# Rounding the cosine's argument on ScalarE, and one token block's transposes four rounds later, in a fused linear-attention, routing and expert kernel

## The chip, the cores and the metric

The kernel runs on one core of a Trainium2 chip. The metric is the device time of one execution in microseconds; the lower the better. The runs given for the kernel before are three: 988.22, 986.93 and 984.45 us, with a median of 986.93 us.

## What is computed

A gated linear attention over 4 x 8 heads of 768 steps gives 3072 token rows of 384 values. A router then gives every token to one of 8 experts, 384 tokens each. Each expert is a two-layer network with a relu. Behind it one shared network follows, whose activation is h times cos(h):

```
h = np.maximum(x[mask] @ w1[e], 0.0)      # 384 tokens, 384 -> 1024 -> 384
out[mask] = h @ w2[e]
h = x @ w_in                              # 3072 tokens, 384 -> 2048
g = h * np.cos(h)
return (g @ w_out)                        # 2048 -> 384
```

## The kernel before, in words

Attention and routing take the first third of the time and are not touched. The rest is one loop over the 8 experts, in which each engine runs its own program (`body` under `experts`) and the programs meet at semaphores. Each product is made three times from operands split into a high and a low part (`product`, L1159 to L1161): high times high, high times low, low times high. So ScalarE writes the high part of every activation, VectorE the low part, and the weights of the next expert are split too: ScalarE writes `w_hi` (L698) and GpSimd `w_lo` (L565), in six pieces of 1024 columns per expert.

An expert has two parts. In the first, 8 tiles of the relu layer are made and summed into `acc`. In the second, the shared network, 16 tiles of 128 hidden units are made: this is the loop `for s in range(M2 + ...)` of each engine, here "the rounds". In round s TensorE makes hidden tile s (nine matmuls, `produced`) and, from round 3 on, adds the second product of tile s-3 (nine matmuls, from `h_hi` and `h_lo`, waiting for `lo_done` of that tile). The last expert makes no next tokens and no next weights.

Between them a tile passes back and forth between ScalarE and VectorE, each of which takes its instructions strictly in the order written:

- ScalarE, round s: `h_hi` of tile s-2 (L677), the sine of tile s-1 (L681), `turn` of tile s (L687: h/2pi + 1/4 from PSUM), then in rounds 7 and 8 `x_hi` of the next expert's token block 1 and 2 (L647), then in rounds 4 to 9 one weight piece `w_hi` (L698).
- VectorE, round s: `h_lo` of tile s-2 (L975), `turn` times h for tile s-1 (L979, "the multiply"), then `whole` of tile s (L983: add and subtract a large constant, which rounds to the nearest integer) and `frac` of tile s (L985: turn - whole), then `x_lo` of a token block (L951).
- GpSimd: one `w_lo` piece (L565) as soon as ScalarE has written the `w_hi` piece.
- TensorE: the transposes of token block 1 of the next expert at the end of round 7, of block 2 at the end of round 8 (`turn_tokens`, L1154). Those of block 2 wait until VectorE has written `x_lo` of block 1, since both go through the same PSUM bank. (Block 0 is turned at the end of the first part.)

SyncE loads the next expert's weights once TensorE has used the old ones; GpSimd gathers the tokens of the expert after next once all three blocks are transposed, behind the scatters of the finished expert.

Of the kernel before, what the change touches and what calls it, by code (L numbers as in the profile page):

```python
# [8 lines left out]
ALU = mybir.AluOpType  # L9
# [4 lines left out]
def build(nc, q_dram, k_dram, v_dram, f_dram, wg_dram, w1_dram, w2_dram, win_dram, wout_dram, out_dram):  # L14

    P = 128
# [44 lines left out]
    EXPERT_PIECES = (COLS - COL_W1) // PIECE  # L61
    G = 3
    LAG1, LAG2 = 2, 3
    XT_AT = 6
    TWO_PI = 6.283185307179586
    TWO_PI_BELOW = 6.2831850
    ROUND = 1.5 * 2.0 ** 23
# [5 lines left out]
    with ctx:  # L73
        def sb(name, shape, dt=F32, where=ctx):
            return where.enter_context(nc.sbuf_tensor(name, shape, dt))
# [8 lines left out]
        w_raw_at = -(-nc.sbuf_base // 32) * 32  # L84
        w_raw = sb("w_raw", [P, COLS])
        quarter = sb("quarter", [P, 1])

        att = ExitStack()
        causal = sb("causal", [P, P], where=att)
# [484 lines left out]
        def _(act):  # L574
# [65 lines left out]
            rounds(act, (counts(0, COARSE), counts(1, PASSES)))  # L640


            act.wait_ge(quarter_set, 1)

            def tokens_hi(e, d):
                act.wait_ge(xt_turned, KD * e + d + 1)
                nc.scalar.copy(x_hi[:, d, :], xt_first[d] if isinstance(e, int) and e == 0 else xt_ps).then_inc(x_hi_done, 1)  # L647
# [13 lines left out]
            def body(e, first, last):  # L661
                for m in range(LAG1, M1):
                    relu_hi(e, m, first)
                for d in range(KD):
                    if d < KD - 1:
                        act.wait_ge(m_made, (KD - 1) * e + d + 1)
                    else:
                        act.wait_ge(consumed, e * MM + M1)
                    nc.scalar.copy(m_hi[:, d, :], acc[d]).then_inc(m_hi_done, 1)
                if not last:  # L670
                    tokens_hi(e + 1, 0)
                for s in range(M2 + 2):
                    if s >= 2:
                        m = M1 + s - 2
                        act.wait_ge(g_set, e * M2 + s - 1)
                        act.wait_ge(consumed, e * MM + m - G + 1)
                        nc.scalar.copy(h_hi[:, m % G, :], turn[:, m % G, :]).then_inc(hi_done, 1)  # L677
                    if 1 <= s <= M2:
                        m = M1 + s - 1
                        act.wait_ge(frac_set, e * M2 + s)  # L680
                        nc.scalar.activation(turn[:, m % G, :], turn[:, m % G, :], ACT.Sin, scale=TWO_PI_BELOW).then_inc(cos_set, 1)  # L681
                    if s < M2:
                        m = M1 + s
                        act.wait_ge(produced, e * MM + m + 1)
                        if not first or s >= G:
                            act.wait_ge(lo_done, e * MM + m - G + 1)
                        nc.scalar.activation(turn[:, m % G, :], hid[m % NB], ACT.Identity, bias=quarter[:, 0:1],  # L687
                                             scale=1.0 / TWO_PI).then_inc(turn_set, 1)
                    if not last and XT_AT < s < XT_AT + KD:
                        tokens_hi(e + 1, s - XT_AT)  # L690
                    if not last and s >= 4 and s < 4 + EXPERT_PIECES:
                        i = s - 4
                        if i == 0:
                            act.wait_ge(w1_in, 16 * (e + 1))
                        if i == EXPERT_PIECES // 2:
                            act.wait_ge(w2_in, 16 * (e + 1))
                        cols = slice(COL_W1 + i * PIECE, COL_W1 + (i + 1) * PIECE)
                        nc.scalar.copy(w_hi[:, cols], w_raw[:, cols]).then_inc(w_hi_done, 1)  # L698
                if not last:
                    for m in range(LAG1):  # L700
                        relu_hi(e + 1, m, False)
                if not first:
                    act.wait_ge(scattered, e * (16 * TT))
                for t in range(TT):
                    if t < TT - 1:
                        act.wait_ge(y_made, e * (TT - 1) + t + 1)
                    else:
                        act.wait_ge(consumed, (e + 1) * MM)
                    nc.scalar.copy(yo[:, t, :], acc[t]).then_inc(yo_set, 1)  # L709
# [3 lines left out]
        def _(dve):  # L713
# [17 lines left out]
            for k in range(PASSES):  # L731
                nxt = WIDTH[k + 1] if k + 1 < PASSES else 0.0
                then(nc.vector.tensor_scalar(stepd[:, k:k + 1], levf[:], nxt - WIDTH[k], -WIDTH[k], ALU.mult, ALU.add))
            nc.vector.memset(quarter[:], 0.25).then_inc(quarter_set, 1)

            def decays(n, start=False):
                dve.wait_ge(f_done, n + 1)
# [211 lines left out]
            def tokens_lo(e, d):  # L949
                dve.wait_ge(x_hi_done, KD * e + d + 1)  # L950
                nc.vector.tensor_tensor(x_lo[:, d, :], xt_first[d] if isinstance(e, int) and e == 0 else xt_ps, x_hi[:, d, :].bitcast(F32), ALU.subtract).then_inc(x_lo_done, 1)  # L951
# [11 lines left out]
            def body(e, first, last):  # L963
                for m in range(LAG1, M1):
                    relu_lo(e, m)
                for d in range(KD):
                    dve.wait_ge(m_hi_done, KD * e + d + 1)
                    nc.vector.tensor_tensor(m_lo[:, d, :], acc[d], m_hi[:, d, :].bitcast(F32), ALU.subtract).then_inc(m_lo_done, 1)  # L968
                if not last:
                    tokens_lo(e + 1, 0)  # L970
                for s in range(M2 + 2):
                    if s >= 2:
                        m = M1 + s - 2
                        dve.wait_ge(hi_done, e * MM + m + 1)
                        nc.vector.tensor_tensor(h_lo[:, m % G, :], turn[:, m % G, :], h_hi[:, m % G, :].bitcast(F32), ALU.subtract).then_inc(lo_done, 1)  # L975
                    if 1 <= s <= M2:
                        m = M1 + s - 1
                        dve.wait_ge(cos_set, e * M2 + s)
                        nc.vector.tensor_tensor(turn[:, m % G, :], hid[m % NB], turn[:, m % G, :], ALU.mult).then_inc(g_set, 1)  # L979
                    if s < M2:  # L980
                        m = M1 + s
                        dve.wait_ge(turn_set, e * M2 + s + 1)
                        nc.vector.tensor_scalar(whole[:, s % 2, :], turn[:, m % G, :], ROUND, ROUND, ALU.add, ALU.subtract).then_inc(whole_set, 1)  # L983
                        dve.wait_ge(whole_set, e * M2 + s + 1)
                        nc.vector.tensor_tensor(turn[:, m % G, :], turn[:, m % G, :], whole[:, s % 2, :], ALU.subtract).then_inc(frac_set, 1)  # L985
                    if not last and XT_AT < s < XT_AT + KD:
                        tokens_lo(e + 1, s - XT_AT)
                if not last:
                    for m in range(LAG1):
                        relu_lo(e + 1, m)  # L990
# [3 lines left out]
        def _(pe):  # L994
# [199 lines left out]
            def body(e, first, last):  # L1194
# [23 lines left out]
                for s in range(M2 + LAG2):  # L1218
                    if s < M2:
                        m = M1 + s  # L1220
                        free(m)
                        for d in range(KD):
                            if s == 0:
                                pe.wait_ge(m_lo_done, KD * e + d + 1)
                            i = product(hid[m % NB], [w_in(w)[:, d, s * P:(s + 1) * P] for w in halves],
                                        (m_hi[:, d, :], m_lo[:, d, :]), d == 0, d == KD - 1)
                        i.then_inc(produced, 1)
                    elif not last and s - M2 < LAG1:
                        if s == M2:
                            tokens_ready(e + 1)  # L1230
                        make_1(e + 1, s - M2, False)
                    j = s - LAG2
                    if j >= 0:
                        m = M1 + j
                        slot(m)
                        if j == 0:
                            pe.wait_ge(m_lo_done, KD * (e + 1))
                        for t in range(TT):
                            tok = slice(t * P, (t + 1) * P)
                            a, x = (h_hi[:, m % G, tok], h_lo[:, m % G, tok]), [w_out(w)[:, j, :] for w in halves]  # L1240
                            i = product(acc[t], a, x, j == 0, j == M2 - 1)
                            if j == M2 - 1 and t < TT - 1:
                                i.then_inc(y_made, 1)
                        i.then_inc(consumed, 1)
                    if not last and XT_AT < s < XT_AT + KD:
                        turn_tokens(e + 1, s - XT_AT)
            experts(pe, body)


# [19 lines left out]
```

## Time and profile before

| | |
|---|---|
| runs | 988.22, 986.93, 984.45 us (median 986.93) |
| profiled execution, span from first to last instruction | 984.0 us |
| what lies around the span | not shown apart; the span is 0.45 us under the fastest run |
| busy share of the span | TensorE 87%, VectorE 66%, ScalarE 39%, GpSimd 24% |
| granted TensorE clock, mean | 0.929 |

The page has one line per engine, forty slices of the span, and the groups of instructions with what ended the idle time before them. Every expert but the last runs nearly the same way, so one expert can be read for seven. In the timeline a row is the start (us), the duration (us), engine, line, operation and tiles, and in brackets how long the engine sat idle before it and who ended that.

### The profile page before, as it was taken

Reading aid. Unit: us, or ns where it says so; the run is one execution under the profiler, and the core shown is the slowest. Engines: PE = TensorE matmul, PEld = TensorE weight load, DVE = VectorE, ACT = ScalarE, POOL = GpSimd, SP = SyncE. Lnnn points to the kernel's source line nnn. Section 1 sums busy time; section 2 is a strip of 40 time slices with the busy share of each in tenths; the row PEclk is TensorE's granted clock in tenths of the full one; section 3 lists DMA queues with packets and bytes.
Section 4 is the critical chain, followed back from the end, with each engine's and each line's share of the span. In section 5 each row is a group of like instructions: output and inputs, shape, how many; then the busy total and the mean of one; then the engine's idle time right before and its main releaser. Section 6 shows DMA issues by size and latency. Waiting matters only on the chain.

```text
span 984.0 us, 15321 instructions
## 1 busy us (share of the span) xinstructions
PE 859.1 (87%) x5474; PEld 810.3 (82%) x5474; DVE 652.3 (66%) x1287; ACT 383.1 (39%) x693; POOL 237.8 (24%) x182
## 2 busy tenths in 40 slices
PE   5999999564355599999999999999999999999996
PEld 4878787443344498999899899899899989989996
DVE  6999999947777328817835943962881782693463
ACT  1232223101433026526534543642652652563343
POOL 3000000698000403222320420502322232141001
PEclk8999999855667699999999999999999999999998
DMA  9976668500000121013013004003101301300000
GB/s 227 181 141 124 133 128 217 185 17 0 1 0 0 49 69 60 1 51 126 1 49 128 0 32 144 0 0 117 59 0 50 125 0 48 128 0 24 1 1 24
DMA packets 120839, 65.01 MB, mean 66 GB/s; under 512 B 101728, under 2 KB 115040, under 8 KB 120416
## 3 DMA queue, kind: packets, MB, share of 16 engines
q1 hardware_dynamic: 91392, 46.02, 18.8%
q10 hardware_dynamic: 26336, 9.05, 4.2%
q0 software_dynamic: 3072, 9.44, 2.9%
q8 instruction: 22, 0.36, 0.2%
q14 instruction: 17, 0.14, 0.0%
HBM read 55.06 MB, written 9.44 MB: 66 GB/s over the span
## 4 chain that ended last, share of the span: by engine, by line
PE 52%; DVE 27%; issue 12%; ACT 5%; DMA 1%; POOL 1%; SPq 1%; DVEq 0%; ACTq 0%; POOLq 0%
PE ps L1159 14%; PE ps L1161 14%; PE ps L1160 14%; DVE whole L983 5%; DVE h_lo L975 3%; DVE b L756 2%; DVE junk L878 2%; ACT turn L687 2%; DVE after L742 2%; PE ps L1037 2%; PE ps L1039 2%; PE ps L1116 1%; DVE turn L979 1%; DVE at L786 1%; PE ps L1026 1%
## 5 line engine op out<-in xcount | busy, mean ns | idle before, releaser
L565 POOL TENSOR_TENSOR w_lo<-w_raw,w_hi 128x1024 fp32r<-128x1024 f32 x42 | 102.4, 2443 | 248.4 <-ACT w_hi L698 248.3
L955 DVE SCALAR_TENSOR_TENSOR h_lo<-ps,h_hi 128x384 fp32r<-128x384 f32 x64 | 35.7, 557 | 153.9 <-ACT h_hi L654 138.1
L1159 PE MATMUL ps<-m_hi,w_hi 128*128 128x384 f32 x384 | 131.7, 343 | 1.1 <-DVE m_lo L968 0.4
L1159 PE MATMUL ps<-w_hi,h_hi 128*128 128x384 f32 x384 | 130.8, 340 | 1.0
L1160 PE MATMUL ps<-m_lo,w_hi 128*128 128x384 f32 x384 | 130.1, 339 | 0.0
L1161 PE MATMUL ps<-m_hi,w_lo 128*128 128x384 f32 x384 | 130.0, 338 | 0.0
L1161 PE MATMUL ps<-w_hi,h_lo 128*128 128x384 f32 x384 | 129.8, 338 | 0.0
L1160 PE MATMUL ps<-w_lo,h_hi 128*128 128x384 f32 x384 | 129.7, 338 | 0.0
L975 DVE TENSOR_TENSOR h_lo<-turn,h_hi 128x384 fp32r<-128x384 f32 x128 | 110.6, 864 | 12.0 <-ACT h_hi L677 12.0
L983 DVE TENSOR_SCALAR whole<-turn 128x384 f32<-128x384 f32 x128 | 84.8, 662 | 39.8 <-ACT turn L687 39.8
L681 ACT ACTIVATE turn<-turn 128x384 f32<-128x384 f32 x128 | 67.3, 525 | 90.2 <-DVE turn L985 90.1
L687 ACT ACTIVATE turn<-ps,quarter 128x384 f32<-128x384 f32 x128 | 73.1, 571 | 44.0 <-PE ps L1161 43.8
L654 ACT ACTIVATE h_hi<-ps 128x384 fp32r<-128x384 f32 x64 | 31.5, 492 | 147.5 <-PE ps L1161 147.5
L979 DVE TENSOR_TENSOR turn<-ps,turn 128x384 f32<-128x384 f32 x128 | 71.1, 555 | 16.4 <-ACT turn L681 5.0
L569 POOL DMA_INDIRECT out_dram<-yo,idx x24 | 23.4, 977 | 239.0 <-ACT yo L709 234.1
L1159 PEld LDWEIGHTS ps<-w_hi,h_hi 128*128 128x128 f32 x384 | 72.6, 189 | 5.0 <-DVE h_lo L975 4.8
L1159 PEld LDWEIGHTS ps<-m_hi,w_hi 128*128 128x128 f32 x384 | 72.6, 189 | 4.2 <-DVE m_lo L968 2.6
L677 ACT CAST h_hi<-turn 128x384 fp32r<-128x384 f32 x128 | 65.4, 511 | 26.5 <-DVE turn L979 26.5
L985 DVE TENSOR_TENSOR turn<-turn,whole 128x384 f32<-128x384 f32 x128 | 71.5, 559 | 4.4
L1160 PEld LDWEIGHTS ps<-m_lo,w_hi 128*128 128x128 f32 x384 | 72.8, 190 | 0.0
L1161 PEld LDWEIGHTS ps<-m_hi,w_lo 128*128 128x128 f32 x384 | 72.8, 190 | 0.0
L1160 PEld LDWEIGHTS ps<-w_lo,h_hi 128*128 128x128 f32 x384 | 72.6, 189 | 0.0
(172 smaller groups left out, 1765.5 us busy)
## 6 DMA issues: line engine op xcount, KB each, us to landing
w_raw<-in_moe_w_dram SPq DMA_DIRECT2D x16, 1536.0 KB, 6.8
zqk<-in_f_logit_dram SPq DMA_DIRECT2D x24, 192.0 KB, 4.3
zqk<-in_q_dram SPq DMA_DIRECT2D x24, 192.0 KB, 3.2
zqk<-in_k_dram SPq DMA_DIRECT2D x24, 192.0 KB, 4.0
x_rows<-y ACTq DMA_DIRECT2D x24, 192.0 KB, 3.7
vin<-in_v_dram ACTq DMA_DIRECT2D x22, 192.0 KB, 2.8
w_raw<-in_moe_w_in_dram SPq DMA_DIRECT2D x3, 1024.0 KB, 6.7
w_raw<-in_moe_w_out_dram SPq DMA_DIRECT2D x1, 3072.0 KB, 14.9
```

The costliest lines, as they stand in the source:

```text
L565: nc.gpsimd.tensor_tensor(w_lo[:, cols], w_raw[:, cols], w_hi[:, cols].bitcast(F32), ALU.subtract).then_inc(w_lo_done, 1)
L677: nc.scalar.copy(h_hi[:, m % G, :], turn[:, m % G, :]).then_inc(hi_done, 1)
L681: nc.scalar.activation(turn[:, m % G, :], turn[:, m % G, :], ACT.Sin, scale=TWO_PI_BELOW).then_inc(cos_set, 1)
L687: nc.scalar.activation(turn[:, m % G, :], hid[m % NB], ACT.Identity, bias=quarter[:, 0:1], scale=1.0 / TWO_PI).then_inc(turn_set, 1)
L955: nc.vector.scalar_tensor_tensor(h_lo[:, m % G, :], hid[m % NB], 0.0, h_hi[:, m % G, :].bitcast(F32), ALU.max, ALU.subtract).then_inc(lo_d ...
L975: nc.vector.tensor_tensor(h_lo[:, m % G, :], turn[:, m % G, :], h_hi[:, m % G, :].bitcast(F32), ALU.subtract).then_inc(lo_done, 1)
L979: nc.vector.tensor_tensor(turn[:, m % G, :], hid[m % NB], turn[:, m % G, :], ALU.mult).then_inc(g_set, 1)
L983: nc.vector.tensor_scalar(whole[:, s % 2, :], turn[:, m % G, :], ROUND, ROUND, ALU.add, ALU.subtract).then_inc(whole_set, 1)
L985: nc.vector.tensor_tensor(turn[:, m % G, :], turn[:, m % G, :], whole[:, s % 2, :], ALU.subtract).then_inc(frac_set, 1)
L1159: nc.tensor.matmul(out, w[0], x[0], start=first, stop=False)
L1160: nc.tensor.matmul(out, w[0], x[1], start=False, stop=False)
L1161: return nc.tensor.matmul(out, w[1], x[0], start=False, stop=last)
```

## The change

The transposes, `x_hi` and `x_lo` of block 2 move from round 8 to round 11 (block 1 stays in round 7). `whole` is now written by ScalarE, as turn + ROUND, behind a wait for its own `turn` and one for the `frac` that last read the buffer. VectorE makes `frac` in one instruction from it, (whole - ROUND) - turn, which is the old value negated; the sine's scale is negated to match. A column `rounder` holds the constant.

```
-    XT_AT = 6
+    XT_AT = {7: 1, 11: 2}
...
+        rounder = sb("rounder", [P, 1])
...
-            act.wait_ge(quarter_set, 1)
+            act.wait_ge(quarter_set, 2)
...
-                        nc.scalar.activation(turn[:, m % G, :], turn[:, m % G, :], ACT.Sin, scale=TWO_PI_BELOW).then_inc(cos_set, 1)
+                        nc.scalar.activation(turn[:, m % G, :], turn[:, m % G, :], ACT.Sin, scale=-TWO_PI_BELOW).then_inc(cos_set, 1)
...
                         nc.scalar.activation(turn[:, m % G, :], hid[m % NB], ACT.Identity, bias=quarter[:, 0:1],
                                              scale=1.0 / TWO_PI).then_inc(turn_set, 1)
-                    if not last and XT_AT < s < XT_AT + KD:
-                        tokens_hi(e + 1, s - XT_AT)
+                        act.wait_ge(turn_set, e * M2 + s + 1)
+                        if not first or s >= 2:
+                            act.wait_ge(frac_set, e * M2 + s - 1)
+                        nc.scalar.activation(whole[:, s % 2, :], turn[:, m % G, :], ACT.Identity, bias=rounder[:, 0:1]).then_inc(whole_set, 1)
+                    if not last and s in XT_AT:
+                        tokens_hi(e + 1, XT_AT[s])
...
+            nc.vector.memset(rounder[:], ROUND).then_inc(quarter_set, 1)
...
-                        dve.wait_ge(turn_set, e * M2 + s + 1)
-                        nc.vector.tensor_scalar(whole[:, s % 2, :], turn[:, m % G, :], ROUND, ROUND, ALU.add, ALU.subtract).then_inc(whole_set, 1)
                         dve.wait_ge(whole_set, e * M2 + s + 1)
-                        nc.vector.tensor_tensor(turn[:, m % G, :], turn[:, m % G, :], whole[:, s % 2, :], ALU.subtract).then_inc(frac_set, 1)
-                    if not last and XT_AT < s < XT_AT + KD:
-                        tokens_lo(e + 1, s - XT_AT)
+                        nc.vector.scalar_tensor_tensor(turn[:, m % G, :], whole[:, s % 2, :], ROUND, turn[:, m % G, :], ALU.subtract, ALU.subtract).then_inc(frac_set, 1)
+                    if not last and s in XT_AT:
+                        tokens_lo(e + 1, XT_AT[s])
...
-                    if not last and XT_AT < s < XT_AT + KD:
-                        turn_tokens(e + 1, s - XT_AT)
+                    if not last and s in XT_AT:
+                        turn_tokens(e + 1, XT_AT[s])
```

## Rows read from the trace of the kernel before

**Rows 1.** Waits of TensorE from 364 us on: engine, tile, releaser, total, times, longest.

```profile
PE ps L1154 <- DVE x_lo L951: 12.7, 7, 1.8
```

**Rows 2.** Windows: busy us of each engine (x instructions), granted clock, DMA share, GB/s.

```profile
528.70:561.70 33.00, 31.00 (x179) 29.98 (x177) 29.72 (x40) 20.82 (x38) 14.68 (x6) 1.00 0.13 45
...
448.20:482.80 34.60, 32.73 (x180) 32.06 (x179) 31.17 (x43) 21.90 (x39) 14.40 (x6) 0.95 0.12 43
...
473.30:476.40 3.10, 3.10 (x12) 3.10 (x11) 2.71 (x5) 2.37 (x5) 1.49 (x1) 0.50 0.00 0
553.60:556.70 3.10, 3.10 (x20) 3.10 (x19) 2.82 (x5) 3.02 (x7) 1.49 (x1) 1.00 0.00 0
632.90:636.90 4.00, 4.00 (x16) 4.00 (x16) 3.72 (x5) 3.78 (x7) 2.35 (x1) 0.57 0.00 0
```

**Rows 3.** Timeline, third expert: end of its rounds 8 and 11.

```profile
553.12 0.55 PE L1154 MATMUL ps<-ident,xg 128*128 128x128 f32 x3 [1.83 <-DVE x_lo L951]
553.43 0.42 PE L1159 MATMUL ps<-m_hi,w_hi 128*128 128x384 f32 x1
...
561.03 0.55 DVE L975 TENSOR_TENSOR h_lo<-turn,h_hi 128x384 fp32r<-128x384 f32 x1
...
561.64 0.45 PE L1159 MATMUL ps<-w_hi,h_hi 128*128 128x384 f32 x1
```

**Rows 4.** Timeline, third expert: rounds 0 to 4, ScalarE and VectorE.

```profile
528.78 0.58 ACT L687 ACTIVATE turn<-ps,quarter 128x384 f32<-128x384 f32 x1 [1.09 <-PE ps L1161]
...
534.40 0.53 ACT L681 ACTIVATE turn<-turn 128x384 f32<-128x384 f32 x1 [0.35 <-DVE turn L985]
...
535.44 0.35 DVE L983 TENSOR_SCALAR whole<-turn 128x384 f32<-128x384 f32 x1
535.83 0.56 DVE L985 TENSOR_TENSOR turn<-turn,whole 128x384 f32<-128x384 f32 x1
...
536.42 0.53 ACT L681 ACTIVATE turn<-turn 128x384 f32<-128x384 f32 x1 [0.35 <-DVE turn L985]
536.85 0.56 ACT L687 ACTIVATE turn<-ps,quarter 128x384 f32<-128x384 f32 x1
537.32 1.04 ACT L698 CAST w_hi<-w_raw 128x1024 fp32r<-128x1024 f32 x1
```

**Rows 5.** Timeline, third expert: the first two weight pieces, then the third's start.

```profile
538.25 0.51 ACT L677 CAST h_hi<-turn 128x384 fp32r<-128x384 f32 x1
538.44 2.39 POOL L565 TENSOR_TENSOR w_lo<-w_raw,w_hi 128x1024 fp32r<-128x1024 f32 x1 [26.70 <-ACT w_hi L698]
538.66 0.52 ACT L681 ACTIVATE turn<-turn 128x384 f32<-128x384 f32 x1
538.79 2.45 DVE L975 TENSOR_TENSOR h_lo<-turn,h_hi 128x384 fp32r<-128x384 f32 x1 [0.40 <-ACT h_hi L677]
541.17 0.55 DVE L979 TENSOR_TENSOR turn<-ps,turn 128x384 f32<-128x384 f32 x1
541.33 2.41 POOL L565 TENSOR_TENSOR w_lo<-w_raw,w_hi 128x1024 fp32r<-128x1024 f32 x1 [0.50 <-ACT w_hi L698]
541.64 2.31 DVE L983 TENSOR_SCALAR whole<-turn 128x384 f32<-128x384 f32 x1
543.98 0.56 DVE L985 TENSOR_TENSOR turn<-turn,whole 128x384 f32<-128x384 f32 x1
546.59 2.40 POOL L565 TENSOR_TENSOR w_lo<-w_raw,w_hi 128x1024 fp32r<-128x1024 f32 x1 [2.85 <-ACT w_hi L698]
```

**Rows 6.** By line, all experts: duration ns, minimum/median/maximum.

```profile
L975 DVE TENSOR_TENSOR h_lo<-turn,h_hi x128: 548/551/2466, 372.8 to 971.8; 128x384 fp32r<-128x384 f32 x128
L985 DVE TENSOR_TENSOR turn<-turn,whole x128: 557/559/563, 370.0 to 969.5; 128x384 f32<-128x384 f32 x128
```

**Rows 7.** Timeline, third expert: `x_hi` of round 7 and the piece behind it.

```profile
547.89 0.48 ACT L647 CAST x_hi<-ps 128x384 fp32r<-128x384 f32 x1
548.27 1.05 ACT L698 CAST w_hi<-w_raw 128x1024 fp32r<-128x1024 f32 x1
```

**Rows 8.** Timeline: GpSimd's first scatter behind an expert's six pieces.

```profile
583.64 1.01 POOL L569 DMA_INDIRECT out_dram<-yo,idx  x1 [23.34 <-ACT yo L709]
```

## The prediction

> **What bounds the kernel now.** I read the page first: TensorE is busy 87% of the span and in the expert loop nearly all of it, so a change there pays only where TensorE waits. The waits of TensorE give one candidate: seven times, once per expert that has a successor, the transposes of block 2 stand until VectorE has written `x_lo` of block 1, 12.7 us in all [rows 1]. The naive reading is that moving them gives back 12.7 us. I then followed one expert, the third, from its first `turn` at 528.78 us [rows 4] to the second product of tile 8, which TensorE starts at 561.64, 32.86 us later [rows 3]. In that window TensorE is busy 31.0 of 33.0 us and VectorE 29.7 [rows 2]: nearly as full.
>
> What the reader is to see is the end of that stretch. `h_lo` of tile 8 ends at 561.03 + 0.55 = 561.58, and TensorE begins the product that needs it 0.06 us later [rows 3]. So after its 1.83 us at the transposes TensorE still arrives early at round 11. It is held by the chain that passes a tile between ScalarE and VectorE; the stall in round 8 only takes waiting that would otherwise fall a little later, at `h_lo`. Behind round 11 the chain runs at 2.02 us a round (sine at 534.40, next at 536.42 [rows 4]) and TensorE at 18 matmuls, about 3.1 us, so it waits no more. **What counts is when `h_lo` of tile 8 is done**, 32.80 us after the first `turn`, and what TensorE has to do behind it.
>
> The chain has two parts. Rounds 0 to 4 catch up on tiles that TensorE made ahead, at 2.02 us a round. Rounds 4 to 9 carry the six weight pieces. A piece keeps GpSimd busy for 2.4 us, and a VectorE instruction that starts inside it lasts until it is over: `h_lo` 2.45 us in place of 0.55, then `whole` 2.31 in place of 0.35 [rows 4, 5]. Two pieces and their two rounds so take 8.15 us (538.44 to 546.59 [rows 5]), against 6.2 for TensorE.
>
> **The clock.** In the second expert, behind the stall, the granted clock is 0.50, the 1.2 GHz level: 12 matmuls in 3.10 us, where the third expert, at full clock, has 20 [rows 2]. The fourth shows it too (0.57 over 4.0 us [rows 2]), the other five not. Eight matmuls of 3.1/18 = 0.17 are 1.4 us, of which the wait of about 0.2 in round 11 is saved: some 1.2 us for each, 2.4 in this execution. The three runs lie 2.48 and 1.29 us apart, about two and one such drops, so by this estimate the median run has two more than the profiled one. That is how I read its span of 984.0 against the median of 986.93. Without drops the span would be 981.6.
>
> **Part one, the transposes.** `x_hi` of block 2 leaves round 8, where it stands before a weight piece on ScalarE's queue; it takes 0.38 us there (547.89 to 548.27 in round 7 [rows 7]), counted below. On TensorE three transposes put the next matmul off by 0.31 us (553.12 to 553.43) and that one runs longer than its like, 0.42 [rows 3]: together I take 0.4 us. Before, they lay ahead of the wait in round 11 and were paid by it. Now they come behind it, at the end of round 11, uncovered: +0.4 us an expert. `x_lo` of block 1 is by then four rounds old, so their own wait is gone. No DMA hangs on them but the gather: GpSimd reaches its wait for the last block only behind the scatters, over 23 us after the last piece [rows 8], so three rounds (9.3 us) later is still early. SyncE's loads wait for products, not for transposes.
>
> **Part two, `whole`.** Removed: VectorE's 0.35 us (0.39 to the next start [rows 4]). Added: a ScalarE instruction that waits for the `turn` just before it, so that the engine drains first. Its wait for `frac` of two rounds ago costs nothing, since the sine ahead of it has already waited for a later `frac`. No row shows this instruction. The nearest are `turn` itself, the same function with a bias column from PSUM, 0.56, and `h_hi`, SBUF to SBUF without one, 0.51 [rows 4, 5]. A copy from PSUM takes 0.48 [rows 7], so SBUF costs 0.03 more; I take 0.56 + 0.03, rounded to 0.60, with 0.51 as the lower end. The next instruction starts 0.10 before its end, as behind `turn` (536.85, 0.56, 537.32 [rows 4]). The hand-over of a semaphore is 0.03 to 0.04 (535.44 + 0.35 to 535.83). `frac` with three operands is still two SBUF streams of 384; I keep 0.56. Behind the new wait stand, on ScalarE, `x_hi`, the weight piece and the next `h_hi`; for them wait VectorE, GpSimd and so the next blocked instruction.
>
> *Catching up.* The cycle is now sine, 0.43 to `turn`, 0.60 to `whole`, 0.63 to `frac`, 0.59 to the next sine: 2.25 us in place of 2.02. Four rounds: +0.92.
>
> *The first piece.* From `turn` to `w_hi` it was 0.47 [rows 4]; it is now 0.60 + 0.50 = 1.10: +0.63. GpSimd's first piece starts 9.66 + 0.92 + 0.63 = 11.21 us after the first `turn`.
>
> *The first pair*, from that start. `h_hi` -0.19 (538.25), sine 0.22, `turn` 0.65, `whole` 1.25, `w_hi` 1.75, so the second piece at 1.75 + 1.04 + 0.08 = 2.87 (before 2.89). `h_lo` is held until 2.80, the multiply starts at 2.73 as now [rows 5], `frac` could start at 3.20 and finds the second piece running: held, as `whole` was, until 2.87 + 2.41 + 0.41 = 5.69 (0.41 by which the held `h_lo` outlasts its piece). Sine 5.72, `turn` 6.15, `w_hi` 7.25, third piece 8.37 in place of 8.15: +0.22. What VectorE saves, ScalarE adds.
>
> *The other two pairs*, in the same way from the third piece: round 7 with `x_hi` puts the fourth piece at 3.25 and `frac` of tile 7 at 3.22, too close to call. If the piece is first, `frac` ends at 6.1, the fifth piece starts at 8.8, the sixth at 11.6, `frac` of tile 9 is held to 14.5 and `h_lo` of tile 8 ends at 14.9. If `frac` is first, the sixth piece holds `h_lo` itself, to 14.8. Before it was 561.58 - 546.59 = 15.0. So -0.1; the `x_hi` that left is what makes up for `whole` here.
>
> *Sum for one expert*: 0.92 + 0.63 + 0.22 - 0.1 + 0.4 = 2.07; for seven 14.5. With the drops left out (the new waits, at `h_lo` in rounds 8 to 11, are about 1.4 us or less each, and a lower clock there is mostly hidden in them): 984.0 - 2.4 + 14.5 = **996.1 us**. With 0.51 in place of 0.60 the same steps give 1.3 an expert, 990.7. With two drops, uncovered, it is 998.5. The last expert has no pieces and stays at TensorE's pace. The extra memset lies at the start, long before its use; the sign of the scale and the second count of `quarter_set` cost nothing.
>
> **Rivals.**
> (1) *VectorE's load is the bound, and relieving it takes the waits away.* For it: 29.7 of 33.0 us busy [rows 2]. Then the 2.0 us that TensorE lacks in each window go: 984.0 - 2.4 - 7 x 2.0 = 967.6. Against it: much of that busy time is being held by GpSimd [rows 5], which the new `frac` inherits, and the cycle gets longer by ScalarE's part. It decides if `frac` slips in ahead of the piece in each pair, for which the piece would have to start 0.33 later than worked out. The Trainium skill, "Perfetto Trace Analysis", section "Optimizing Scalar/DVE Operations", says that moving work from VectorE to ScalarE may make sense where VectorE is saturated; by that rule this rival is the outcome. Chance 0.13.
> (2) *The new `frac` is not held by GpSimd.* The old one never was (563 ns at most, against 2466 for `h_lo` [rows 6]), but it always followed `whole`, which had sat out the piece. If it is free, `frac` ends at 3.76 in place of 5.69 in the first pair, the pair falls to about 6.4 us, TensorE's pace, and the result is as in (1), 967.6. The Trainium skill, "SBUF — State Buffer", section "Who interferes with whom", says that a VectorE instruction with two SBUF inputs contends with a GpSimd instruction that reads SBUF; by it the new `frac` is held. The trace shows that for `h_lo`, at 2466 ns, and for no three-operand instruction. Chance 0.08.
> (3) *The added ScalarE time is mostly hidden* (shorter instruction, another order at the pieces): 0 to 1.3 us an expert, 982 to 991. Chance 0.29.
> (4) My forecast, 0.50, its own range 990 to 998.5.
>
> **How the numbers follow.** A measurement of this kernel can tell about 0.5% from no change, 4.9 us: faster is under 982.0, slower over 991.9. Of the forecast's 0.50 I put 0.46 over that line and 0.04 within (its low end); of rival (3)'s 0.29, 0.27 within and 0.02 under. With rivals (1) and (2), faster is 0.02 + 0.13 + 0.08 = 0.23, the same 0.31, slower 0.46. The range leaves out the full gain, some 0.16, and a little above: 976 to 999.
>
> **What would show it.** Right: ScalarE's `whole` at about 0.60 us, sines 2.25 us apart in rounds 1 to 4, the first piece 11.2 us and `h_lo` of tile 8 34.4 us behind the first `turn`, `frac` or `h_lo` held by every piece, TensorE waiting no more for `x_lo` but for `h_lo` in rounds 8 to 11, by about 4 us in all. Wrong: `frac` never over 0.6 us, or TensorE without waits in rounds 5 to 11.

## The result, and the profile after

The changed kernel takes 999.92 us (median of 4 runs, 998.88 to 1000.23); the kernel before 985.83 us (median of 4 runs, its three and a fourth beside the changed kernel). The ratio is 1.0136 (95% interval 1.0112 to 1.0159): **slower by 1.4%**, where slower was forecast. The predicted 996.1 us is 3.8 us short, and the range, which ended at 999.0, misses the time by 0.9 us.

First TensorE's waits in the changed kernel, from 364 us on (columns as in rows 1):

```profile
PE ps L1163 <- DVE h_lo L981: 22.5, 22, 1.6
```

The wait for `x_lo` of [rows 1], 12.7 us, is gone. In its place stand 22.5 us of waits for `h_lo`, twenty-two of them, 3.2 us in each of the seven experts (about 4 were forecast): the stall did not go, it moved and grew. The window that answers to the first of [rows 2], from the third expert's first `turn` (533.47 us) to the second product of tile 8:

```profile
533.40:568.10 34.70, 31.43 (x176) 29.48 (x174) 26.33 (x30) 26.97 (x48) 14.71 (x6) 1.00 0.12 43
```

It lasts 34.7 us in place of 33.0. VectorE is busy 26.3 us in place of 29.7, as the change means it to be, ScalarE 27.0 in place of 20.8, and TensorE still has its 31 us of work. VectorE was relieved and the stretch got longer.

Minimum, median and maximum of the new instructions over all experts (as in rows 6):

```profile
L693 ACT ACTIVATE whole<-turn,rounder x128: 614/617/621, 370.7 to 983.3; 128x384 f32<-128x384 f32 x128
L989 DVE SCALAR_TENSOR_TENSOR turn<-whole,turn x128: 542/558/2502, 371.3 to 983.9; 128x384 f32<-128x384 f32 x128
L981 DVE TENSOR_TENSOR h_lo<-turn,h_hi x128: 543/551/2471, 374.8 to 986.2; 128x384 fp32r<-128x384 f32 x128
```

`whole` takes 617 ns, where 600 was taken. The new `frac` is held for up to 2502 ns, like `h_lo`; that is what the Trainium skill, "SBUF — State Buffer", section "Who interferes with whom", says of a VectorE instruction with two SBUF inputs against a GpSimd instruction that reads SBUF, and rival (2) falls with it.

Then the third expert's timeline: its first `turn`, and rows of rounds 4 to 11 (answers to rows 4, 5 and 3):

```profile
533.47 0.58 ACT L688 ACTIVATE turn<-ps,quarter 128x384 f32<-128x384 f32 x1 [1.10 <-PE ps L1165]
...
542.65 0.57 ACT L688 ACTIVATE turn<-ps,quarter 128x384 f32<-128x384 f32 x1
...
544.88 2.41 POOL L566 TENSOR_TENSOR w_lo<-w_raw,w_hi 128x1024 fp32r<-128x1024 f32 x1 [28.45 <-ACT w_hi L703]
...
553.29 2.38 POOL L566 TENSOR_TENSOR w_lo<-w_raw,w_hi 128x1024 fp32r<-128x1024 f32 x1 [3.11 <-ACT w_hi L703]
...
559.73 2.39 POOL L566 TENSOR_TENSOR w_lo<-w_raw,w_hi 128x1024 fp32r<-128x1024 f32 x1 [0.43 <-ACT w_hi L703]
...
560.11 2.43 DVE L989 SCALAR_TENSOR_TENSOR turn<-whole,turn 128x384 f32<-128x384 f32 x1
...
565.24 2.37 POOL L566 TENSOR_TENSOR w_lo<-w_raw,w_hi 128x1024 fp32r<-128x1024 f32 x1 [3.12 <-ACT w_hi L703]
...
565.60 2.42 DVE L981 TENSOR_TENSOR h_lo<-turn,h_hi 128x384 fp32r<-128x384 f32 x1 [0.79 <-ACT h_hi L678]
...
568.08 0.44 PE L1163 MATMUL ps<-w_hi,h_hi 128*128 128x384 f32 x1 [1.61 <-DVE h_lo L981]
```

Read from the first `turn` at 533.47: `turn` of tile 4 comes at 9.18 us (8.07 before, 8.99 predicted), the first piece at 11.41 (9.66; 11.21), the first pair of pieces takes 8.41 us (8.15; 8.37), `h_lo` of tile 8 ends at 34.55 (32.80; 34.4), and TensorE has waited 1.61 us for it in that round alone. The last piece (565.24) holds `h_lo` of tile 8 itself, the second of the two outcomes that were worked out; `frac` of tile 8, held at 560.11, plays a part below.

### The profile page after: what moved, and what is told of

It is laid out like the page before. It is cut to its first block, busy times and chain, and to the rows that moved or that the text cites. A ratio compares the mean times of both kernels' runs of the same rounds, so it can differ in the third digit from the quotient of the medians.

```text
span 998.2 us, 15448 instructions
## 1 busy us (share of the span) xinstructions
PE 864.9 (87%) x5474; PEld 808.5 (81%) x5474; DVE 609.3 (61%) x1160; ACT 454.5 (46%) x821; POOL 238.4 (24%) x182
## 4 chain that ended last, share of the span: by engine, by line
PE 50%; DVE 26%; issue 12%; ACT 8%; DMA 1%; POOL 1%; SPq 1%; DVEq 0%; ACTq 0%; POOLq 0%
PE ps L1163 14%; PE ps L1165 13%; PE ps L1164 13%; DVE h_lo L981 5%; DVE turn L989 4%; ACT turn L688 3%; DVE b L762 2%; DVE junk L884 2%; DVE after L748 2%; ACT w_hi L703 2%; PE ps L1041 2%; ACT whole L693 2%; PE ps L1043 1%; PE ps L1120 1%; DVE turn L985 1%
## 5 line engine op out<-in xcount | busy, mean ns | idle before, releaser
L1163 PE MATMUL ps<-w_hi,h_hi 128*128 128x384 f32 x384 | 134.3, 350 | 23.3 <-DVE h_lo L981 22.5
L989 DVE SCALAR_TENSOR_TENSOR turn<-whole,turn 128x384 f32<-128x384 f32 x128 | 97.9, 765 | 92.6 <-ACT whole L693 92.6
L981 DVE TENSOR_TENSOR h_lo<-turn,h_hi 128x384 fp32r<-128x384 f32 x128 | 122.4, 956 | 22.1 <-ACT h_hi L678 21.3
L693 ACT ACTIVATE whole<-turn,rounder 128x384 f32<-128x384 f32 x128 | 79.0, 617 | 4.6
L678 ACT CAST h_hi<-turn 128x384 fp32r<-128x384 f32 x128 | 64.5, 504 | 23.3 <-DVE turn L985 22.5
```

The source lines that it names most:

```text
L693: nc.scalar.activation(whole[:, s % 2, :], turn[:, m % G, :], ACT.Identity, bias=rounder[:, 0:1]).then_inc(whole_set, 1)
L989: nc.vector.scalar_tensor_tensor(turn[:, m % G, :], whole[:, s % 2, :], ROUND, turn[:, m % G, :], ALU.subtract, ALU.subtract).then_inc(fra ...
L1163: nc.tensor.matmul(out, w[0], x[0], start=first, stop=False)
```

## The experiments

The runs of one kernel differ by up to 8 us, so below each kernel also has the length of one expert: the time from the first `turn` of an expert to the first `turn` of the next, in the one execution of it that was profiled. In the kernel before this is 79.2 to 79.3 us (80.5 where the clock fell); in the changed kernel 81.4, with 82.0 for the first expert. The seventh, ahead of the last expert, is 0.2 to 0.4 us shorter in every kernel and is left out here. This length also leaves out what lies ahead of the first `turn`.

**Each part alone.** First only the transposes:

```
-    XT_AT = 6
+    XT_AT = {7: 1, 11: 2}
...
```

(The tests that use `XT_AT` change as in the change itself. From round 8 to 11 is three rounds; the title's four is the distance to block 1's transposes in round 7.)

> Only the transposes are moved (block 2 to round 11); VectorE still rounds. Chain theory: the stall at x_lo vanishes but TensorE then waits for h_lo in rounds 9 to 11, and the end is still h_lo of tile 8. With x_hi and x_lo of block 2 out of round 8 the fifth weight piece starts about 0.7 us earlier and so does that h_lo; the transposes cost 0.4 us behind it. An expert goes from 79.24 to about 79.0 us, some 2 us in all, and the clock drops of before (1.2 us each) may go: 981 to 985 us. Rival (the stall is a loss of its own): 12.7 us and the drops come back, about 971 us.

Measured: 984.47 us (ratio 0.9984, 0.9964 to 1.0003), an expert 79.1 to 79.2 us, no change that can be told. Its waits of TensorE:

```profile
PE ps L1159 <- DVE h_lo L975: 9.4, 14, 0.7
```

The 12.7 us for `x_lo` are gone and 9.4 us for `h_lo` stand in their place, a little less because the fifth piece starts 0.57 us earlier behind the first `turn`, and the uncovered transposes (0.33 us, below) take most of that back. The naive reading falls.

Then only the rounding, in the changed kernel:

```
-    XT_AT = {7: 1, 11: 2}
+    XT_AT = {7: 1, 8: 2}
```

> Only the rounding goes to ScalarE; the transposes of block 2 stay in round 8. Chain theory: x_hi of block 2 is back ahead of the fifth weight piece (+0.4 us on the chain), the transposes are covered again by the wait in round 11 (-0.4): an expert stays at 81.4 +- 0.4 us and the time at 998 to 1003 us. If the later fifth piece lets frac of tile 8 start ahead of it, an expert falls by some 1.5 us, 989 us. Rival (the loss lies in the moved transposes): an expert back near 79.3 us, 986 us.

Measured: 988.16 us (1.0030, 1.0012 to 1.0047), an expert 79.65 us: the second of the outcomes named. **So the two parts do not add up:** the transposes alone give -0.1 us an expert, the rounding alone +0.4, both together +2.1. The third expert of this kernel, round 8 and after, says why:

```profile
560.25 2.81 POOL L566 TENSOR_TENSOR w_lo<-w_raw,w_hi 128x1024 fp32r<-128x1024 f32 x1 [0.81 <-ACT w_hi L703]
...
560.25 0.55 DVE L989 SCALAR_TENSOR_TENSOR turn<-whole,turn 128x384 f32<-128x384 f32 x1
...
561.18 2.30 DVE L981 TENSOR_TENSOR h_lo<-turn,h_hi 128x384 fp32r<-128x384 f32 x1
...
563.49 2.40 POOL L566 TENSOR_TENSOR w_lo<-w_raw,w_hi 128x1024 fp32r<-128x1024 f32 x1 [0.42 <-ACT w_hi L703]
...
566.23 0.54 DVE L981 TENSOR_TENSOR h_lo<-turn,h_hi 128x384 fp32r<-128x384 f32 x1
```

`x_hi` of block 2 still stands ahead of the fifth piece on ScalarE, so the piece comes 0.34 us later behind the first `turn`, at the very time at which VectorE starts `frac` of tile 8, and `frac` runs free in 0.55 us. In the changed kernel the piece is there 0.38 us before `frac` (559.73 against 560.11) and holds it for 2.43. The two kernels have equal numbers of held instructions (28 `h_lo` and 14 `frac`); what differs is which ones. While `frac` of tile 8 is held, ScalarE cannot make that tile's sine nor, behind it, the next `w_hi`, and the sixth piece starts 5.51 us after the fifth (565.24 against 559.73). Here the fifth piece holds `h_lo` of tile 7 instead (561.18), ScalarE goes on, and the sixth follows after 3.24 us (563.49). `h_lo` of tile 8 is then held by no piece; it ends at 566.77, 33.1 us behind the first `turn` (533.65) in place of 34.55.

**Is it the order, or the work?** If it is the order, then more work for ScalarE in the place that `x_hi` left makes the changed kernel faster:

```
...
+                    if not last and s == 8:
+                        if not first:
+                            act.wait_ge(spare_set, e)
+                        nc.scalar.copy(spare[:], x_hi[:, 0, :].bitcast(F32)).then_inc(spare_set, 1)
```

> The changed kernel with one more ScalarE copy (384 columns to a spare tile, about 0.4 us) in round 8, in the place that x_hi of block 2 left; nothing else moves. Theory of order: the changed kernel loses because its fifth weight piece now starts ahead of frac of tile 8 and holds it; 0.4 us of extra work puts the piece behind it again, and frac of tile 8 takes 0.55 us in place of 2.43. The kernel with more work is then faster: an expert 79.6 + 0.4 = 80.0 us in place of 81.4, about 990 us. Rival (a plain sum of work on ScalarE): 81.4 to 81.8 us, 1000 to 1003 us.

Measured: 989.81 us (1.0030 against before, 1.0002 to 1.0057; ten runs, 988.71 to 995.19), an expert 79.97 us. The median is 10 us less than the changed kernel's, for one instruction more in each expert that has pieces. Its timeline in round 8 of the third expert:

```profile
554.41 0.49 ACT L701 CAST spare<-x_hi 128x384 bf16<-128x384 f32 x1
...
555.90 0.54 DVE L995 SCALAR_TENSOR_TENSOR turn<-whole,turn 128x384 f32<-128x384 f32 x1
...
555.94 2.77 POOL L568 TENSOR_TENSOR w_lo<-w_raw,w_hi 128x1024 fp32r<-128x1024 f32 x1 [0.85 <-ACT w_hi L709]
```

`frac` starts 0.04 us ahead of the piece, and `h_lo` of tile 8 ends 33.1 us behind the first `turn`, as with the rounding alone. A plain sum of ScalarE's work cannot explain a gain; the order at the fifth piece does.

**The uncovered transposes.** The changed kernel with `XT_AT = {7: 1, 10: 2}`:

> The changed kernel with the transposes of block 2 one round earlier, in round 10, ahead of the wait for h_lo of tile 8 (1.6 us). Chain theory: their 0.4 us is covered again, an expert goes from 81.37 to 80.97 us and the whole by 2.8 us, to about 997 us. Rival (the transposes cost nothing where they are, all of the loss is ScalarE's): 81.37 us and 1000 us as now.

Measured: 999.42 us, 1.0129 (1.0104 to 1.0154), which can't be told from the changed kernel; but an expert takes 81.06 us in place of 81.38. That is the 0.33 us which three transposes delay TensorE by (in the changed kernel the matmuls around them, 569.58 and 570.26, are 0.68 apart, where 0.35 is usual). So the transposes cost what the rows say, where they are uncovered. The 2.3 us that this makes in seven experts does not show in the times: the profiled run (1000.66 us) spent 2.9 us more ahead of its first `turn` than the changed kernel's (373.0 against 370.1), and the other four have no trace here.

**Without the holding.** The changed kernel with GpSimd writing zeros instead of reading two operands, and the same edit in the kernel before:

```
-                        nc.gpsimd.tensor_tensor(w_lo[:, cols], w_raw[:, cols], w_hi[:, cols].bitcast(F32), ALU.subtract).then_inc(w_lo_done, 1)
+                        nc.gpsimd.memset(w_lo[:, cols].bitcast(F32), 0.0).then_inc(w_lo_done, 1)
```

> The changed kernel, in which GpSimd writes zeros in place of the low part of the next expert's weights, so that it reads nothing from SBUF while VectorE works (the low part of the weights of experts 2 to 8 is left out). Theory that VectorE is held by GpSimd's reads and that this makes the chain longer than TensorE's work: h_lo and frac stay at 0.55 us in every round, TensorE's waits for h_lo shrink from 22.5 us to under 4, an expert takes about 77 us and the whole about 970 us. Rival (ScalarE's longer round alone sets the chain): an expert stays at 80 us or more.

> The kernel before, with GpSimd writing zeros in place of the low part of the next expert's weights (left out as in the changed kernel's twin). Holding theory: VectorE is never held, TensorE sets the pace, an expert takes 77.0 us as in the twin of the changed kernel, so that without holding the whole change is worth nothing but some 0.6 us in the first expert: 966 to 969 us. Rival (ScalarE's longer round costs by itself): the changed twin's 77.02 us stays over this one's by 0.5 us or more.

Measured: 968.86 us (0.9828, 0.9794 to 0.9861) with 77.02 us an expert for the one, 964.79 us (0.9772, 0.9747 to 0.9797) with 76.55 for the other. In the first, over all experts:

```profile
L981 DVE TENSOR_TENSOR h_lo<-turn,h_hi x128: 548/551/560, 373.6 to 954.4; 128x384 fp32r<-128x384 f32 x128
L989 DVE SCALAR_TENSOR_TENSOR turn<-whole,turn x128: 557/558/561, 370.1 to 952.1; 128x384 f32<-128x384 f32 x128
```

No VectorE instruction is held any more. The piece is also shorter, 0.96 us in place of 2.4, but its length is not what counts: beside each of the 42 pieces an `h_lo` starts 0.38 to 0.39 us into the piece, takes 0.56 us and ends ahead of the piece. In the changed kernel the `h_lo` that starts 0.37 us into the first piece (545.25 against 544.88) takes 2.47 us and ends 0.43 behind it. What is left between the two, 0.47 us an expert, is ScalarE's longer round by itself, and nearly all of it has one place: TensorE's product of tile 0 in round 3 is 0.4 us late in the first of the two (the matmul ahead of it starts at 527.72, its own first two at 528.18 and 528.46, where 0.17 apart is usual), because `h_lo` of tile 0 ends only at 528.05. The forecast has no wait there. So of the change's 2.1 us an expert, about 1.7 come through the holding.

**The pieces spread out.** If held rounds are the bound, pieces in every other round should free TensorE. The kernel before, and the changed one, with

```
+    PIECE_AT = (4, 6, 8, 10, 12, 14)
...
-                    if not last and s >= 4 and s < 4 + EXPERT_PIECES:
-                        i = s - 4
+                    if not last and s in PIECE_AT:
+                        i = PIECE_AT.index(s)
```

> The kernel before with its six weight pieces in every other round (4, 6, 8, 10, 12, 14) in place of rounds 4 to 9. Chain theory: two rounds then hold one piece, 2 x 2.02 + 1.9 = 5.9 us against TensorE's 6.2, so TensorE waits no more: an expert about 77.1 us, and the whole about 968 us. Rival (the stalls come from the transposes or from the sum of VectorE's work, whatever its order): an expert stays near 79.2 us, 984 us.

> The changed kernel with the pieces spread in the same way. Two rounds: 2 x 2.27 + 1.9 = 6.4 us, a little over TensorE's 6.2, with three rounds of slack to start from: an expert 77 to 77.6 us, the whole 969 to 973 us, so nearly all of the change's loss is gone. Rival (ScalarE's longer round costs by itself): the distance to the spread kernel before stays at 2.1 us an expert, 14 us.

Measured: 974.90 us (0.9873, 0.9826 to 0.9920) with 77.58 us an expert, and 980.70 us (0.9932, 0.9898 to 0.9966) with 78.60. The stall in the rounds goes in both (no wait of TensorE for `h_lo` is left but one of 0.7 us in the second kernel), with the work and the transposes as they were. But a new wait takes part of the gain, in the spread kernel before:

```profile
PE ps L1160 <- POOL w_lo L566: 5.5, 7, 0.8
```

The last low part now comes too late for the next expert's first product. In the changed kernel the same wait is 8.1 us, since its two rounds take 6.45 us (pieces at 539.55, 545.99, 552.44) against TensorE's 6.2; 78.6 is therefore more than the 77.6 expected.

**The best version.** The kernel before with `PIECE_AT = (3, 5, 7, 9, 11, 13)`:

> The kernel before with the pieces in rounds 3, 5, 7, 9, 11 and 13. The spread over 4 to 14 left TensorE waiting 0.8 us an expert (5.5 us in all) for the last low part at the first product of the next expert; a round earlier this wait goes. An expert 76.7 to 77.0 us in place of 77.58, the whole some 5 us less than with 4 to 14. Rival (the piece of round 3 falls into the catching up and the lag returns as waits for h_lo): an expert 77.6 us or more.

Measured: **967.99 us, 0.9798 (0.9774 to 0.9821)**, an expert 76.5 to 76.6 us, the same as without any holding. A window of 32.1 us from the third expert's first `turn`:

```profile
526.90:559.00 32.10, 32.10 (x189) 32.03 (x188) 28.38 (x45) 20.59 (x40) 9.66 (x4) 1.00 0.13 46
```

TensorE is busy in all of it, and VectorE (28.4 us) and ScalarE (20.6) nearly as long as before (29.7 and 20.8). This beats both kernels.

**The first expert.** In the changed kernel it takes 82.0 us against 81.4 for the others; before, the first takes as long as the others. Two kernels load the sine's table ahead of the loop, the spread one of before and the changed one, by

```
...
+            nc.scalar.activation(early[:], quarter[:], ACT.Sin, scale=TWO_PI_BELOW)
```

> The kernel before with the pieces spread, and one sine of a column on ScalarE ahead of the expert loop, so that the table of the sine is loaded while TensorE waits for the first tokens. The first expert no longer has 1.28 us of table load between its first turn and its first sine; where that is not hidden the whole falls by up to 1.3 us against the spread kernel alone, to about 967 us. Rival (the load is hidden in the catching up): no difference.

> The changed kernel with one sine of a column ahead of the expert loop, so that the sine's table is loaded there. If the 0.6 us by which its first expert (82.0 us) is longer than the others (81.4) is the table load, which now stands behind turn and whole in one chain, the first expert takes 81.4 us too. Rival (the first expert is longer for another reason): 82.0 us.

Measured: the spread kernel 971.81 us (0.9835, 0.9789 to 0.9881), within the runs of the one without (971.18 to 977.48), its first expert 77.5 us with and without: hidden there. In the changed kernel (one run, 1004.41 us) the first expert takes 81.84 us and the others 81.96 (all of them longer than in the changed kernel; the last section has what the rows show of that): the excess is gone, so the table load was the cause. ScalarE's `whole` of the first tile in the changed kernel, and the load behind it:

```profile
370.69 0.62 ACT L693 ACTIVATE whole<-turn,rounder 128x384 f32<-128x384 f32 x1
371.32 1.28 ACT L682 ACT_TABLE_LOAD   x1
```

Before, the load ran while VectorE made `whole` and `frac`; now it waits its turn behind ScalarE's `whole`.

## Why the prediction was wrong

- **The mechanism inside the rounds held.** That the chain and not the stall in round 8 bounds TensorE, the longer catching up (+1.11 for +0.92), the later first piece (11.41 for 11.21), the pair (8.41 for 8.37), `frac` held like `whole`, `h_lo` of tile 8 at 34.55 for 34.4, the transposes uncovered (0.33 for 0.4): an expert came out 2.1 us longer where the clock had not fallen before, for 2.07 predicted. Rivals (1) and (2) are refuted in place and in amount, and 2.1 us lies over the 1.3 of rival (3). No clock drop was left inside the loop in the changed profile (granted clock 1.00 from 364 to 980 us), as assumed, and the two drops of before cost 1.3 us each (80.5 against 79.2) where 1.2 was taken.
- **The step that failed is the sum from span to time.** I put the sum against the span, 984.0, and gave the 2.9 us between it and the median, 986.93, to two clock drops; what lies around a span was put at nothing. The changed kernel's profiled execution has a span of 998.2 and a time of 999.97: 1.8 us lie around it, and 1.7 to 1.8 around every run of either kernel whose span is on record. So by estimate the profiled execution of before took some 985.7 us. Of the 3.8 us by which 996.1 was short this is the largest term, and it alone carries the time out of the range.
- **The second term is the first expert's table load**, a ScalarE item in the chain that the working did not have: 82.0 us in place of 81.4, 0.6 us.
- **The third is the part ahead of the loop.** The first `turn` stands at 369.0 us before and at 370.1 after, 1.0 us that belongs to no edit; over the profiles of this study it lies between 368.7 and 373.7 us. So the spacing of the three runs, 2.48 and 1.29 us, which I read as two clock drops and one, need not be drops alone. The spread of the runs does go with the clock: of the 47 runs of the kernel before that stand beside the experiments, those with a mean granted clock of 0.937 or more took 983.1 to 986.1 us, those with 0.930 or less 986.7 to 991.5. How many drops the three runs had, no row shows.
- **The fourth is the last expert**, which was to stay at TensorE's pace. From its first `turn` to the end it takes 58.2 us in place of 57.75, in this kernel and in the one with the rounding alone. Some 0.24 us of that is the wait for `h_lo` of tile 0 again: TensorE's product of that tile starts 4.62 us behind the first `turn` in place of 4.48, and its second matmul 4.90 in place of 4.66. Together the terms are 1.8 + 0.6 + 1.0 + 0.4 = 3.8 us, of which the 1.0 lies within that scatter.
- **One step was right as a sum and wrong as an account.** I booked the departure of `x_hi` from round 8 as a gain that makes up for `whole`. Without the rounding it is one, too small to measure. With the rounding it is what brings the fifth piece ahead of `frac` of tile 8: with `x_hi`, or a copy of 0.49 us, left in its place the expert is 1.4 to 1.7 us shorter. I had worked out the near tie for tile 7 and not the one for tile 8, since I took each part as a step along one chain and never reckoned the rounding without the move. Nor did I see that a held `frac` keeps ScalarE, and with it the next piece, waiting, where a held `h_lo` does not.

## What to carry to other kernels

A stall that the profile names is worth removing only if nothing holds the same engine a little later: ask which wait would come next, and when what it waits for is done. Busy time of an engine that another can hold is not load: VectorE lost 3.4 us of it in this stretch and the stretch grew. Where one engine's instruction can hold another's, the order in which they arrive, and which instruction is caught, can matter more than their work: here 0.4 us of order was worth 1.4 to 1.7 us an expert; spreading the pieces that cause the holding (2.0% here) beat every change to the work itself.

## What the runs showed that was not expected

The pace of the same matmuls differs between stretches and kernels at full granted clock: one tile of the first part, 18 matmuls, takes 3.12 us in most of the profiles, but 3.18 us in the first part of the first expert of the kernel before and of the same kernel with GpSimd writing zeros, and in every expert of the changed kernel with the early table, where every expert is also 0.6 us longer. No run here shows why, or that the one makes the other.

An instruction of VectorE that starts 0.04 us ahead of GpSimd's piece runs free (0.54 us) and GpSimd's takes 2.77 us in place of 2.4; one that starts 0.38 us behind it is held for 2.43 us.
